# A second attention batch moved behind the first expert slot, with the expert weights loaded earlier and the first values on a second queue

## The edit

The second batch's units start at step 17, with expert slot 0. Steps 12 to 16 only drain the first batch. Five steps without an expert slot are put in behind slots 5, 7, 8, 10 and 11 of the first batch's experts, so that from the second batch's slot 0 on, unit and slot meet as before. SyncE asks for the expert weights behind the first batch's last loads, with one semaphore for each of the four kinds, and they are split from step 12 on (two pieces a step), each slot waiting for its kind. The 22 loads of the first batch's values are asked for by ScalarE, before its first computation. The ring of buffers for queries and keys has four places in place of three.

```diff
-FIRST_SLOT = UNITS + 5
+DRAIN = LAG_BACK + 1
+FIRST_SLOT = UNITS + DRAIN
+APART = (5, 7, 8, 10, 11)
-RING = 3
+RING = 4
-SPLIT_FROM, SPLIT_PER = 9, 2
+RAW_LOADS = (4, 4, 5, 2)
+SPLIT_FROM, SPLIT_PER = 12, 2
+def unit_at(t):
+    if 0 <= t < UNITS:
+        return t
+    n = t - DRAIN
+    return n if UNITS <= n <= LAST_UNIT else None
+def steps_in_order():
+    order = [(t, None) for t in range(FIRST_SLOT)]
+    t = FIRST_SLOT
+    for b in range(B - 1):
+        for s in range(SLOTS):
+            order.append((t, (b, s)))
+            t += 1
+            if b == 0 and s in APART:
+                order.append((t, None))
+                t += 1
+    return order
@@ the order of loads on SyncE @@
     load_pair(3)
+    load_projection(0)
     copy_v(0, 1)
+    load_projection(1)
+    load_values_and_outputs()
     for b in range(1, B):
         load_global(b, 0)
         load_pair(4 * b)
         load_pair(4 * b + 1)
-        if b == 1:
-            load_weights()
@@ load_v(0, 0) and load_v(0, 1) ask for nothing on SyncE now; ScalarE, ahead of everything else @@
+def load_values(queue, a, vl_h, vg_h, b, hf):
+    h = slice(b * H + 4 * hf, b * H + 4 * hf + 4)
+    for c in range(5):
+        queue.dma_start(a.VW[0:SG, hf, c, :, 0:DH], vg_h[h, :, :].rearrange("h p d -> p h d")).then_inc(a.v_loaded[hf], 16)
+        queue.dma_start(a.VW[SG:P, hf, c, :, 0:DH],
+                        vl_h[h, 96 * c:96 * c + 96, :].rearrange("h p d -> p h d")).then_inc(a.v_loaded[hf], 16)
+    queue.dma_start(a.VW[96:P, hf, 9, :, 0:DH],
+                    vl_h[h, SL - SG:SL, :].rearrange("h p d -> p h d")).then_inc(a.v_loaded[hf], 16)
...
+                for hf in range(2):
+                    load_values(act, a, vl_h, vg_h, 0, hf)
                 act.wait_ge(a.dve_set, 2)
@@ TensorE @@
-                for t in range(STEPS):
+                for t, slot in ORDER:
                     at.turn_probs(t)
-                    if not shared(t):
-                        at.turn(t)
-                        at.turn_back(t)
-                        at.weigh(t)
-                        at.scores(t)
+                    if not slot:
+                        if shared(t):
+                            at.weigh(t)
+                            at.turn(t)
+                            at.scores(t)
+                            at.turn_back(t)
+                        else:
+                            at.turn(t)
+                            at.turn_back(t)
+                            at.weigh(t)
+                            at.scores(t)
                         continue
@@ the expert slots wait for the pieces they need @@
-            if not b:
-                pe.wait_ge(a.w_split, len(keep.pieces))
+        if not b and s < 3:
+            pe.wait_ge(a.w_split, 4 * s + 4)
```

More of the change, by code:

```diff
@@ L105, in results_before, with units_to, step_of, scored_to @@
     return 10 * (n // UNITS) + 5 * (n % UNITS // 6) + min(n % 6, 4)
[L108 to L114, removed]
+def unit_at(t):
[3 more added lines that the diff above has]
+    return n if UNITS <= n <= LAST_UNIT else None
+def units_to(t):
+    if t < UNITS:
+        return t + 1
+    return min(max(t - DRAIN + 1, UNITS), LAST_UNIT + 1)
+def step_of(n):
+    return n if n < UNITS else n + DRAIN
+def scored_to(t):
+    return scored_before(units_to(t))
+def results_to(t):
+    return results_before(units_to(t)) if t >= 0 else 0
 def place(n):
@@ L130, in turning @@
         return 0
-    b, i = divmod(t, UNITS)
+    if 9 <= t < 9 + DRAIN:
+        return None
+    b, i = divmod(t if t < 9 else t - DRAIN, UNITS)
     if i not in table:
@@ L156, in experts_turned @@
         return 0
-    b, s = slot_of(t)
+    b, s = SLOT_AT[t] or SLOT_AT[t - 1]
     return MIXED * b + max(0, s - 3)
@@ L194, in attention_memory @@
     a.pool_set, a.dve_set = M.sem("pool_set"), M.sem("dve_set")
-    a.raw_loaded, a.split_step, a.w_split = M.sem("raw_loaded"), M.sem("split_step"), M.sem("w_split")
+    a.raw_loaded = [M.sem(f"raw_loaded_{kind}") for kind in "qkvo"]
+    a.split_step, a.w_split = M.sem("split_step"), M.sem("w_split")
     a.g_turned, a.k_turned, a.q_turned = M.sem("g_turned"), M.sem("k_turned"), M.sem("q_turned")
@@ L275, in load_v @@
     def load_v(b, hf):
-        h = slice(b * H + 4 * hf, b * H + 4 * hf + 4)
         if b:
             sp.wait_ge(a.weighed, UNITS * b - UNITS + 6 * hf + 6)
[L279 to L284, removed]
+            load_values(sp, a, vl_h, vg_h, b, hf)
     def copy_v(b, hf):
@@ L294, in copy_v, with load_projection, load_values_and_outputs @@
                          a.VW[at:at + n, hf, src:src + count, :, :]).then_inc(a.v_copied[hf], 16)
[L296 to L299, removed]
+    def load_projection(kind):
         for x in range(4):
-            sp.dma_start(e.raw_v[:, :, DH * x:DH * x + DH], moe_wv[x, :, :].rearrange("(c p) k -> p c k", p=P)).then_inc(a.raw_loaded, 16)
-        sp.dma_start(e.raw_v[:, :, 4 * DH:4 * DH + 4], moe_w_gate.rearrange("(c p) e -> p c e", p=P)).then_inc(a.raw_loaded, 16)
+            sp.dma_start(e.raw_qk[:, kind, :, x, :], (moe_wq, moe_wk)[kind][x, :, :].rearrange("(c p) k -> p c k", p=P)
+                         ).then_inc(a.raw_loaded[kind], 16)
+    def load_values_and_outputs():
+        for x in range(4):
+            sp.dma_start(e.raw_v[:, :, DH * x:DH * x + DH], moe_wv[x, :, :].rearrange("(c p) k -> p c k", p=P)).then_inc(a.raw_loaded[2], 16)
+        sp.dma_start(e.raw_v[:, :, 4 * DH:4 * DH + 4], moe_w_gate.rearrange("(c p) e -> p c e", p=P)).then_inc(a.raw_loaded[2], 16)
         for k in range(2):
-            sp.dma_start(e.raw_o[:, k, :], moe_wo[2 * k:2 * k + 2, :, :].rearrange("r k n -> (r k) n")).then_inc(a.raw_loaded, 16)
+            sp.dma_start(e.raw_o[:, k, :], moe_wo[2 * k:2 * k + 2, :, :].rearrange("r k n -> (r k) n")).then_inc(a.raw_loaded[3], 16)
     load_global(0, 0)
@@ L381, in p_bank @@
     def p_bank(n):
-        return keep.bank_A[:, :] if n % 2 == 0 or shared(n + LAG_TURN) else keep.bank_S[:, 0, :]
+        return keep.bank_A[:, :] if n % 2 == 0 or shared(step_of(n)) else keep.bank_S[:, 0, :]
     def o_bank(n):
-        if shared(n + LAG_WEIGH):
+        if shared(step_of(n)):
             return keep.bank_U[:, 0, :]
@@ L389, in x_bank @@
     def x_bank(n):
-        return keep.bank_A[:, :] if shared(n + LAG_BACK) else keep.bank_W[:, 0, :]
+        return keep.bank_A[:, :] if shared(step_of(n)) else keep.bank_W[:, 0, :]
     def kept_before(t):
@@ L404, in turn @@
         if shared(t):
-            pe.wait_ge(a.pt_kept, min(t - LAG_TURN, LAST_UNIT) + 1)
+            pe.wait_ge(a.pt_kept, units_to(t - LAG_TURN))
+            pe.wait_ge(a.x_kept, results_to(t - 1 - LAG_BACK))
+            kept_before(t - 1)
         if g is not None:
@@ L435, in scores @@
     def scores(t):
-        if t > LAST_UNIT:
+        n = unit_at(t)
+        if n is None:
             return
-        b, hf, v, pair, half = parts(t)
+        b, hf, v, pair, half = parts(n)
         if v == 5:
             return
-        if t:
-            pe.wait_ge(a.added, scored_before(t))
+        if n:
+            pe.wait_ge(a.added, scored_before(n))
         if v < 4 and half == 0:
@@ L494, in weigh @@
     def weigh(t):
-        n = t - LAG_WEIGH
-        if not 0 <= n <= LAST_UNIT:
+        n = unit_at(t - LAG_WEIGH)
+        if n is None:
             return
@@ L576, in exps @@
     def exps(t):
-        n = t - 1
-        if not 0 <= n <= LAST_UNIT or n % 6 == 5:
+        n = unit_at(t - 1)
+        if n is None or n % 6 == 5:
             return
-        act.wait_ge(a.maxed, scored_to(n))
+        act.wait_ge(a.maxed, scored_before(n + 1))
         if n % 6 == 4:
@@ L593, in keep_probs @@
     def keep_probs(t):
-        n = t - LAG_TURN
-        if not 0 <= n <= LAST_UNIT:
+        n = unit_at(t - LAG_TURN)
+        if n is None:
             return
@@ L622, in split_hi @@
     def split_hi(t):
-        for dc in x_split_at(t):
-            b = (t - 10) // UNITS
+        b, chunks = x_split_at(t)
+        for dc in chunks:
             act.wait_ge(a.x_kept, 10 * b + (5 if dc < 2 else 10))
@@ L663, in maxima @@
     def maxima(t):
-        if t > LAST_UNIT or t % 6 == 5:
+        n = unit_at(t)
+        if n is None or n % 6 == 5:
             return
-        b, hf, v, pair, half = parts(t)
+        b, hf, v, pair, half = parts(n)
         ps_S = keep.bank_U
-        dve.wait_ge(a.scored, scored_to(t))
+        done = scored_before(n + 1)
+        dve.wait_ge(a.scored, done)
         if v == 4:
-            if t >= 5:
-                dve.wait_ge(a.turned, t - 4)
+            if n >= 5:
+                dve.wait_ge(a.turned, n - 4)
             most = a.probs_g[:, 0:5, SG:P]
@@ L681, in maxima @@
             return
-        last = t - 2 if v >= 2 else t - 4
+        last = n - 2 if v >= 2 else n - 4
         last = last - 2 if last % 6 >= 2 else last - 4
@@ L685, in maxima @@
             dve.wait_ge(a.turned, last + 1)
-        pr = a.probs[:, place(t), :, :, :]
```

(66 more changed lines are left out.)

43 lines of the change are left out of this document (22 added, 21 removed).

## What the kernel has to compute

```python
# attention: 4 batches, 8 heads, 512 local and 32 global rows, head size 64
s_g = scale * q_g @ concat(k_g, k_l).T;   out_g = softmax(s_g) @ concat(v_g, v_l)
s_ll = where(|i - j| <= 32, scale * q_l @ k_l.T, -1e9);   s_lg = scale * q_l @ k_g.T
out_l = softmax(concat(s_lg, s_ll)) @ concat(v_g, v_l)
x = concat(out_g, out_l)                      # to (4, 576, 512)
# experts: 4 of them, head size 64, the 2 best of each row by x @ w_gate
for e in range(4):
    q, k, v = x @ wq[e], x @ wk[e], x @ wv[e]
    ye = softmax(causal(scale * q @ k.T)) @ v @ wo[e]
    out += gate_weight[e] * ye
# channel mix: two mixed inputs, hidden size 1024
k = max(xk @ w_k, 0);   out = sigmoid(xr @ w_r) * (k * k @ w_v)
```

## The kernel as it stood

| | us |
|---|---|
| median of three executions | 648.84 |
| the profiled execution's own time | 646.07 |
| its span in the trace | 644.4 |
| PE busy (matmuls) | 576.7, 90% of the span |
| DVE busy | 320.4, 50% |
| ACT busy | 276.2, 43% |
| POOL busy | 100.2, 16% |
| mean granted clock of TensorE | 0.968 of full |

### Profiler output for the unedited kernel

The page is one execution under the profiler, slowest core; times in us unless marked ns, Lnnn a source line. Parts: engine busy times, 40 slices in busy tenths (PEclk is TensorE's granted clock), DMA queues, the critical chain, the costliest instruction groups (busy, mean ns, idle before and its releaser), DMA issues. The chain is left out here.

```text
span 644.4 us, 15116 instructions
## 1 busy us (share of the span) xinstructions
PE 576.7 (90%) x6100; PEld 479.1 (74%) x6100; DVE 320.4 (50%) x791; ACT 276.2 (43%) x721; POOL 100.2 (16%) x172
## 2 busy tenths in 40 slices
PE   5776799877999978999699869899999999999998
PEld 3454588555887756877497539798989889898986
DVE  5365625666356554474418440873537444353411
ACT  2366735656356464465434452533223141321401
POOL 2004400312103121022316370300000000000000
PEclk9997889998999989999999788999999999999999
DMA  7787633405134050000122130000000000000000
GB/s 158 182 197 170 156 84 89 101 21 135 35 75 99 18 117 1 2 3 1 44 57 67 52 113 1 1 34 0 34 17 17 33 1 34 17 17 20 15 34 17
DMA packets 75429, 36.53 MB, mean 57 GB/s; under 512 B 68320, under 2 KB 68320, under 8 KB 75360
## 3 DMA queue, kind: packets, MB, share of 16 engines
q1 hardware_dynamic: 75360, 35.56, 21.9%
HBM read 21.77 MB, written 4.46 MB: 41 GB/s over the span
## 5 line engine op out<-in xcount | busy, mean ns | idle before, releaser
L39 PE MATMUL bank_S<-XH,w_kL 128*128 128x256 f32 (+1 forms) x288 | 81.7, 284 | 2.1 <-issue 1.1
L1559 ACT ACTIVATE square<-bank_S 128x512 f32<-128x512 f32 (+1 forms) x36 | 20.6, 574 | 142.2 <-PE bank_S L41 138.9
L40 PE MATMUL bank_S<-XL,w_kH 128*128 128x256 f32 (+1 forms) x288 | 81.2, 282 | 0.0
L41 PE MATMUL bank_S<-XH,w_kH 128*128 128x256 f32 (+1 forms) x288 | 81.2, 282 | 0.0
L39 PEld LDWEIGHTS bank_S<-XH,w_kL 128*128 128x128 f32 x288 | 55.0, 191 | 3.1 <-issue 1.6
L40 PEld LDWEIGHTS bank_S<-XL,w_kH 128*128 128x128 f32 x288 | 55.0, 191 | 0.4
L41 PEld LDWEIGHTS bank_S<-XH,w_kH 128*128 128x128 f32 x288 | 55.0, 191 | 0.0
L39 PE MATMUL bank_W<-w_vH,HL 128*128 128x512 f32 x136 | 53.1, 391 | 0.7 <-DVE HL L1608 0.7
L40 PE MATMUL bank_W<-w_vL,HH 128*128 128x512 f32 x136 | 53.0, 390 | 0.0
L41 PE MATMUL bank_W<-w_vH,HH 128*128 128x512 f32 x136 | 53.0, 390 | 0.0
L1618 DVE TENSOR_TENSOR square<-square 128x512 f32<-128x512 f32 (+1 forms) x36 | 24.7, 688 | 43.4 <-ACT square L1559 43.3
(11 more groups left out here) (242 smaller groups left out, 1434.3 us busy)
## 6 DMA issues: line engine op xcount, KB each, us to landing
out_dram<-gate SPq DMA_DIRECT2D x17, 256.0 KB, 2.0
QKn<-in_k_l_dram SPq DMA_DIRECT2D x32, 128.0 KB, 2.9
QKn<-in_q_l_dram SPq DMA_DIRECT2D x32, 128.0 KB, 2.8
VW<-in_v_l_dram SPq DMA_DIRECT2D x40, 96.0 KB, 2.2
VW<-VW SPq DMA_DIRECT2D x24, 130.0 KB, 3.6
VW<-VW SPq DMA_DIRECT2D x8, 325.0 KB, 3.5
VW<-VW SPq DMA_DIRECT2D x8, 260.0 KB, 4.4
raw_b<-in_moe_w_k_dram SPq DMA_DIRECT2D x8, 256.0 KB, 3.5
```

Of the source, the lines that this page charges most:

```text
L39: nc.tensor.matmul(out, al, bh, start=(starts and k == 0), stop=False)
L40: nc.tensor.matmul(out, ah, bl, start=False, stop=False)
L41: last = nc.tensor.matmul(out, ah, bh, start=False, stop=(ends and k == n - 1))
```

## Expected

Ahead of slot 0 the step chain and loads were taken to bind, in the slots TensorE; -12.2 + 12.5 us, near zero, with perhaps 1 us off for clock, gave 648 us, 8 times in 10 between 642 and 655.

## Measured

Change in run time: +0.97%.

The kernel after takes 654.46 us (median of 7, 652.55 to 658.95), the kernel before, in 7 executions beside it, 650.15 us (644.21 to 651.6). The ratio is 1.0097, 95% interval [1.0061, 1.0133]: slower by about 1%, or 6 us. A second comparison gave 655.42 us and 1.008 [1.0051, 1.011]. The profiled execution took 652.55 us.

The account below looks back on a forecast made before the run.

Parts of the forecast that it names:

- the strong rival: Steps apart: shared bank makes each a 4.2 us serial chain, nothing hidden; 21 us back, 657 us; slower by over 0.5%: 0.26.
- its first QT, at 9.21, moves to about 13.7 ... net 1.3 lost: Kernel start: ScalarE's 22 loads, some 10.6 us, delay its first query copy 4.5 us; the vanished 3.2 us wait leaves 1.3 lost.
- near 68 us: Ahead of slot 0: the first expert matmul comes 12 us earlier, near 68 us.
- the 13.5 us that were forecast: Ahead of slot 0: 19 us in place of 28.2, plus the 4.45 us weight wait gone, some 13.5 us off.
- 5 x 2.5 = 12.5 us come back: First batch's slots: five steps apart, about 3.3 us each with waits, each hiding about 0.8 us, return 12.5 us.
- 4 forecast: First batch's slots: each of the five steps apart hides part of the 12% idle, about 0.8 us.
- perhaps 1 us more off: Slots: a better clock there than the front's 0.89 takes perhaps 1 us more off.

## Looking back

### Why the prediction was wrong

The forecast was 648 us and the kernel took 654.5. The main cause is the late start that ScalarE's own requests give it, which the prediction named and sized at 1.3 us net. With the 22 requests put back on SyncE and all else kept, the kernel took 649.0 and 649.7 us, level with before in both comparisons (ratios 1.0015 and 0.9991), 5 to 6 us under the kernel as changed. Put back, the rest of the change just pays for itself; left on ScalarE, their price is what is lost. The time lies at the upper end of the range forecast, and nearer to the strong rival's 657 us than to 648, but not by the rival's way.

**The step that failed: "its first QT, at 9.21, moves to about 13.7 ... net 1.3 lost".** The form of the term was right and its size wrong: lateness less the wait that it makes vanish. The first queries' copy moved to 19.14 us, by 9.9 and not 4.5. Three things were left out. The 22 requests held ScalarE to 13.9 us and not to 10.6: the first goes out at 0.80 us, and the later ones are longer (singly up to 1.48 us, against the 0.48 taken from SyncE's row). The 1.28 us table load, which in the kernel before was over while the first transfers were landing, comes behind them. And the first copy on ScalarE is not that of the queries but that of the global rows, with 3.85 us of turning and copying on TensorE and VectorE between the two, in both traces. Held 3.3 us longer and with 5.2 us behind the last request in place of the 3.1 us that the forecast leaves, that is the 5.4 us missed. The wait for the second half's global rows, 3.2 us before, took up that much and no more: 9.9 less 3.2 leaves 6.7 us lost where 1.3 had been forecast. The traces come near it. With the requests on ScalarE ahead of its work the first expert queries were copied at 71.3 to 74.1 us in four traces (the changed kernel twice, and twice with other banks), without them at 67.3 to 68.6 us in five, 5.6 us apart on average.

**That it is ScalarE's held time** was shown by two more runs. With 11 of the 22 requests left on ScalarE the first queries were 2.6 us late, less than the 3.2 us wait, and the kernel took 648.8 us beside 650.6 before: no loss. With all 22 put behind the copy of the first queries, only the second copy was late, by 8.3 us at 21.6, and the kernel took 653.8: the loss is there, though TensorE waited for no transfer in the first 90 us. The Trainium skill says in "DMA: Bandwidth & Descriptors", section "Issuing engines are not separate DMA queues", that requesting from several engines only saves the sequencer's time to initiate. What was measured fits it: the values' transfers run beside SyncE's, and the time to initiate them, 11 us that SyncE saved, was put on an engine that had something to do, where it came to 13.1 us. The page calls that time usually small relative to the DMA itself. For one request that agrees (mostly 0.42 to 0.57 us, with a median of 5.3 and 5.4 us from issue to landing in the first 20 us); 22 in a row were not small.

**Why the same late start costs the kernel before nothing.** With only ScalarE's requests added to the kernel before, it took 648.9 us beside 648.7, though its first queries came at 19.0 us too. There the lateness meets two waits, the 3.2 us for global rows and the 4.45 us for the last weights, and 9.9 less 7.65 leaves 2.2 us; in the traces the first expert queries came 1.4 us later. The change takes the second wait away itself, by asking for the weights earlier and splitting them three steps later, and with it what would have hidden the late start. The kernel before with its weights early is like it: its waits for global rows had grown to 7.2 us, adding ScalarE's requests made its first queries 10.0 us late and all of these waits vanish, which leaves 2.8 us, and its first expert queries came 1.3 us later with no loss of time (646.6 us). Both times the sum gives about 1 us more than the trace shows.

**The front, "near 68 us": held.** The first expert matmul started at 68.19 us, partly by luck: the slow first matmuls, which last to 23 us there, last to 33 us in a second trace of the same kernel, and its first expert matmul starts at 70.99. That luck made up for the late start. With the requests on SyncE the saving was larger than the 13.5 us that were forecast: the first expert queries came 14.0 and 15.3 us earlier in two traces.

**The steps apart, "5 x 2.5 = 12.5 us come back": close, for partly other reasons.** With the values on SyncE, and in an execution at full clock from 75 to 180 us, they brought 14.7 us. The five steps are 21.7 us long, 4.3 each and not 3.3. Against this, slots 0 to 2 became 3.7 us shorter (from the first copy of expert queries to the third 19.0 us in place of 22.7), because the second batch's units are only beginning there, which had not been counted: TensorE's matmuls of this stretch are 19.0 us in place of 21.4. The rest, 21.7 - 3.7 - 14.7 = 3.3 us, is hidden in slots 3 to 11, against 4 forecast. Over more traces the price is higher: the slots took 81.6 to 87.7 us in five traces of the old schedule, 84.9 on average, and 96.3 to 104.9 us in six of the new one with shared banks, 101.5 on average, the executions with half clock among them. That places matter was confirmed: with the five steps behind slots 0 to 4 and the requests on SyncE the kernel took 655.5 us, 0.8% over the kernel before where it had been level. So the strong rival of the prediction, a serial chain of 4.2 us a step, was right about the length and wrong that nothing is hidden. Giving the weighted sum and the result turned back a bank each in these steps cut them to 16.9 us together and the kernel to 642.3 us, and to 648.7 with the requests left on ScalarE; 6 to 7 us by the medians either way and up to 10 by the ratios, more than the 4.8 us by which the steps got shorter. What the rest is was not settled; the clock may be a part of it (below).

**The clock, "perhaps 1 us more off": not found.** The mean granted clock of all executions was 0.955 and 0.954 with the values on SyncE, and 0.956 and 0.954 in the kernel before beside them. In both traces of the changed kernel TensorE ran at half clock, 1.2 GHz, for 11 to 13 us behind the third step apart. Two traces of one and the same program, with the values on SyncE, had none and some 20 us of it between 120 and 153 us (granted 1.00 and 1.00 in the two stretches up to 150 us, against 0.77 and 0.58), and the slots took 96.3 and 104.9 us, while that program's medians were 649.0 and 649.7. The stretch makes single traces unlike; it does not explain the 5 to 6 us between medians. It came in five of the six traces with shared banks in all five steps (0.76 or less from 135 to 150 us) and in none of the three with both banks added (1.00 there, and at half clock for no more than some 3 us at a time from 100 to 165 us). These are too few traces to call the banks its cause.

Something is hidden in the medians, too. In 107 executions of the kernel before, the time is some 2.5 us shorter for every 0.01 by which the mean granted clock is higher. By an estimate that takes all kernels to the same clock with this slope, the 22 requests cost the changed kernel 7 to 8 us, the kernel before 1 to 2 us, and kernels with them on SyncE are level with before. That is nearer to what the marks gave, 6.7 and 1.4 us, than the difference of the medians is: the executions of the changed kernel had a mean clock of 0.960, those with the requests on SyncE 0.955.

### What to carry to other kernels

A request for a transfer takes about half a microsecond of the engine that makes it, and up to 1.5 us in a crowded start. Before giving requests to a computing engine, follow the chain from its first instruction, through the other engines, to the first result; the lateness costs what is left after the waits that it makes vanish. If a change also takes away a wait, whatever was hidden in it comes to light.

Steps taken out of an overlapped schedule should be planned with banks of their own: a chain through shared banks had 1.7 us without a matmul in 4.3 us, 1 us of it went with banks of their own, and idle banks were at hand. The combination that the experiments point to, values on SyncE, two more banks in the steps apart and the half's global rows ahead of the copies, took 638.4 us, 1.6% under before. Of this the last part is not shown to help: without it the kernel was 1.4% under before, with overlapping intervals.

### What the hardware showed that was not expected

The granted clock of a stretch doesn't tell the speed of the first matmuls. In the kernel before it reads 1.00 for 15 to 30 us and for 30 to 45 us, yet four turns of 128x128 took 1.11 us until about 32 us and 0.66 us from 34 us on. In the kernel after, whose first matmuls of any number came at 16 us, the long ones ended at 23 us in one execution and at 33 us in another.

Requests get longer in the course of a crowded start. On ScalarE's queue single ones took 0.42 to 0.57 us up to 8.5 us and then up to 0.97 and 1.48 us, and SyncE's pairs of requests for queries grew from 1.06 to 2.61 us. That two engines ask at once is not the condition, or not all of it: up to 8.5 us both asked and ScalarE's stayed short, and with only 11 requests on ScalarE, the last of them out at 6.6 us, SyncE's pair from 8.60 us on still took 2.67 us. What lengthens them stays open.
